# A transformer-like chain on one core: attention of batches 1 to 3 done in pieces between the first expert's steps

## What was changed

Only batch 0's attention and the first four chunks (the first half of F of expert 0) stay ahead of the first step (`attention_first`). `hidden(0)` is followed by chunks 4 and 5. The rest of batch 0, batches 1 to 3, chunks 6 and 7 and the gate logits are split in pieces that need one PSUM bank each (1, 2 or 3) and stand, one to three at a time, between `hidden(i + 1)` and `output(i)` of steps 0 to 17 (`attention_beside(i)` on PE, ACT and DVE).

- The token scores are no longer multiplied: the state scores are copied to SBUF (`s2`) and transposed (`scores_turn`, eight transposes a batch instead of 16 matmuls).
- The gate's weights are finished at step 27 instead of 7. Expert 0's sums are copied unweighted (`add_tile`) and weighted in SBUF beside expert 1's steps (`scale_tile`, 17 instructions).
- `rows_w1` of expert 0 moves from steps 1 to 9 to steps 18 to 21, its `turn`s to 20 and 22, its 24 `states_out` matmuls to step 23, expert 1's chunks from steps 16 to 24 to steps 24 to 30 (two of them at 25 and at 28).
- At the start: `st_bd` is cleared by DVE, the states come by four DMAs instead of sixteen, the first three `w1` chunks by ACT's queue; the low parts of the first four `w1` chunks are made by GpSimd; half of the first eight chunks' products are copied out by DVE (`keep_sw`).
- `load_sw` runs three quarters ahead instead of four, `load_w1` three chunks instead of four.

```diff
     def chunk_steps(e):
-        return [16, 17, 18, 19, 21, 22, 23, 24] if e == 0 else [11, 13, 15, 17, 20, 22, 24, 26]
+        return [24, 25, 25, 26, 28, 28, 29, 30] if e == 0 else [11, 13, 15, 17, 20, 22, 24, 26]
...
-    FIRST_CHUNK_STEPS = [1, 2, 3, 4, 6, 7, 8, 9]
-    FIRST_TURN_STEPS = [5, 10]
+    LOGITS_STEP = 18
+    FIRST_CHUNK_STEPS = [18, 18, 19, 19, 20, 20, 21, 21]
+    FIRST_TURN_STEPS = [20, 22]
...
     # PE
+            def scores_turn(b, k, bank):
+                for v in range(2):
+                    for g in range(G):
+                        j = 2 * k + v
+                        last = tr(PS[:, bank, v * 256 + g * P:v * 256 + (g + 1) * P], s2[:, g, j * P:(j + 1) * P], ident[:, :])
+                last.then_inc(s1_done, 1)
...
+            def attention_beside(i):
+                if i == 0:
+                    pe.wait_ge(sw_out[0], 5)
+                    pe.wait_ge(sw_out[1], 5)
+                    states_chunk(6, 2)
+                    pe.wait_ge(xT_ready, 8)
+                    states_scores(1, 0, 1)
...
+                elif i == 3:
+                    pe.wait_ge(sub_done, 3)
+                    states_weights_turn(0, 1, 1)
+                    pe.wait_ge(x_loaded[2], 16 * J)
+                    pe.wait_ge(sub_done, 4)
+                    x_turn(2, 0, 2)
+                    pe.wait_ge(a2T_ready, 1)
+                    x_turn(2, 1, 3)
...
+            attention_first()
             hidden(0)
-            gate_transposes()
+            pe.wait_ge(sw_out[0], 4)
+            pe.wait_ge(sw_out[1], 4)
+            states_chunk(4, 2)
+            pe.wait_ge(xT_ready, 8)
+            states_chunk(5, 6)
             for i in range(STEPS):
                 e = i // XS
                 if i + 1 < STEPS:
                     hidden(i + 1)
+                attention_beside(i)
+                if i == LOGITS_STEP:
+                    gate_transposes()
...
     # POOL
-            step(pool.memset(st_bd[:, :, :], 0.0))
...
+            for m in range(CD):
+                pool.wait_ge(w1_hi, m + 1)
+                pool.tensor_tensor(w1l[:, m % 2, :], w1raw[:, m % W1_RING, :], w1h[:, m % 2, :].bitcast(F32),
+                                   ALU.subtract).then_inc(w1_lo, 1)
...
     # DVE
             def add_tile(e, t, bank):
                 weight = prob[:, t, e:e + 1]
                 if e == 0:
-                    return V.tensor_scalar(acc[:, t, :], PS[:, bank, :], weight, None, ALU.mult)
+                    return V.tensor_copy(acc[:, t, :], PS[:, bank, :])
+                if e == 1:
+                    dve.wait_ge(acc_scaled, SCALE_ORDER.index(t) + 1)
...
+            def scale_tile(t):
+                dve.wait_ge(*((acc_done, t + 1) if t < XT else (ysum_added, 1)))
+                V.tensor_scalar(acc[:, t, :], acc[:, t, :], prob[:, t, 0:1], None, ALU.mult).then_inc(acc_scaled, 1)
```

More of the change, by code:

```diff
@@ L569, in states_read, with x_turn @@
-            def states_read(b):
-                pe.wait_ge(a2T_ready, b + 1)
-                if b + 1 < B:
-                    pe.wait_ge(sub_done, b + 2)
-                else:
-                    pe.wait_ge(sr_lo, b)
-                if b == 0:
-                    pe.wait_ge(gates_loaded, 48)
+            def x_turn(b, c, bank):
+                for j in range(J):
+                    last = tr(PS[:, bank, j * P:(j + 1) * P], x_in[:, (b + 2) % 3, j, c * P:(c + 1) * P], ident[:, :])
+                last.then_inc(xT_done, 1)
@@ new lines, in states_scores @@
+            def states_scores(b, g, bank):
+                for u in range(2):
+                    last = mm(PS[u * 64:(u + 1) * 64, bank, :], stT_bd[:, b * CD + 2 * g + u, :], xT[:, 2 * g + u, :],
+                              start=True, stop=True)
+                last.then_inc(s2_done, 1)
+            def scores_turn(b, k, bank):
[4 more added lines that the diff above has]
+                last.then_inc(s1_done, 1)
@@ new lines, in weights_turn, with states_weights_turn @@
+            def weights_turn(b, g, bank):
+                for j in range(J):
+                    last = tr(PS[:, bank, j * P:(j + 1) * P], a1[:, j * 256 + g * P:j * 256 + (g + 1) * P], ident[:, :])
+                last.then_inc(a1T_done, 1)
+            def states_weights_turn(b, k, bank):
+                for v in range(2):
+                    for g in range(G):
+                        j = 2 * k + v
+                        last = tr(PS[:, bank, v * 256 + g * P:v * 256 + (g + 1) * P], a2[:, g, j * P:(j + 1) * P], ident[:, :])
+                last.then_inc(a2T_done, 1)
@@ L577, in states_read @@
+            def states_read(b, bank):
+                if b == 0:
                     for k in range(PAIRS):
@@ L897, in exps @@
-            def exps(b):
-                act.wait_ge(sub_done, b + 1)
-                A(a1[:, b % 2, :], a1[:, b % 2, :], ACT.Exp, scale=SCALE).then_inc(exp1_done, 1)
+                dst = st_bd[r * NS:(r + 1) * NS, :, :].rearrange("n (k u) m -> n k u m", u=2)
+                src = state.rearrange("b (g r) n d -> r n (b g) d", r=4)[r]
+                act.dma_start(dst[:, :, r // 2, (r % 2) * DH:(r % 2 + 1) * DH], src).then_inc(state_loaded, 16)
+            for m in range(W1_RING):
+                e, half, c = chunk_of(m)
+                act.dma_start(w1raw[:, m, :], w1[e, c * P:(c + 1) * P, half * BANK:(half + 1) * BANK]).then_inc(w1_loaded[m], 16)
@@ L1019, in copy_x2T @@
                 A(x2T[:, k % 2, :], PS[:, 2, :], ACT.Copy).then_inc(x2T_ready, 1)
-            for i in range(1, STEPS):
+            for i in range(STEPS):
                 e, ls = i // XS, i % XS
@@ L1276, in _ @@
                     low_h(i + 1)
-                if i % 2 == 0 and i // 2 + 2 < E * QUARTERS:
-                    low_sw(i // 2 + 2)
+                q = sw_at(i)
+                if q is not None:
+                    low_sw(q)
                 if sum_at(i):
```

875 lines of the change are left out of this document (566 added, 309 removed).

## The computation

```python
def _attn_ref(x, state):            # x: 4 batches, 8 heads, 512 tokens, 64;  state: 4, 8, 32, 64
    scores = scale * np.matmul(x, state.transpose(0, 1, 3, 2))
    a = softmax(scores);  xread = np.matmul(a, state)        # tokens read the states
    scores2 = scale * np.matmul(state, x.transpose(0, 1, 3, 2))
    a2 = softmax(scores2); sread = np.matmul(a2, x)          # states read the tokens
    return np.concatenate([xread, sread], axis=2)            # 544 rows per batch, 2304 in all

def _moe_ref(x, w_gate, w1, w2):    # D = 512, E = 8 experts, F = 1024
    P = np.exp(x @ w_gate - max)
    for _ in range(8):              # rows and columns normalised in turn
        P /= P.sum(1, keepdims=True) + 1e-09
        P /= P.sum(0, keepdims=True) + 1e-09
        P *= N / E
    for e in range(E):              # every row goes through every expert
        out += P[:, e:e + 1] * (np.maximum(x @ w1[e], 0.0) @ w2[e])
```

## Baseline

| | before |
|---|---|
| median of three runs | 1636.04 us |
| profiled execution, its own time | 1636.03 us |
| its span, first to last instruction | 1634.3 us |
| mean granted TensorE clock | 0.976 of full |
| PE, DVE, ACT, POOL busy | 1573.4, 620.6, 514.6, 50.9 us |
| first `hidden` matmul starts | 109.56 us |

### Its profile

One profiled execution on the slowest core, in us unless ns is written; L12 is line 12 of the kernel. 1 busy time (PEld: TensorE's weight loads), 2 busy tenths in 40 slices (PEclk: granted clock), 3 DMA queues, 4 the chain that ended last, 5 costly groups with the idle time before them and its releaser, 6 DMA issues.

```text
span 1634.3 us, 20591 instructions
## 1 busy us (share of the span) xinstructions
PE 1573.4 (96%) x7384; PEld 1276.1 (78%) x7385; DVE 620.6 (38%) x975; ACT 514.6 (31%) x857; POOL 50.9 (3%) x70
## 2 busy tenths in 40 slices
PE   6889999999999999999999999999999996999997
PEld 5767878877887787788778877887888885888885
DVE  3548334233433433352334234333432226536221
ACT  3452243133223322341333234223322222435121
POOL 0000000000000000000000000000000001121110
PEclk8879999999999999999999999999999996999999
DMA  6342144033313421341233124212301224344110
GB/s 136 104 143 90 49 138 116 20 104 107 87 40 101 124 57 55 103 128 27 88 100 110 31 86 131 70 58 79 103 26 28 95 99 159 129 159 140 39 43 13
DMA packets 112101, 143.59 MB, mean 88 GB/s; under 512 B 33232, under 2 KB 66000, under 8 KB 112016
## 3 DMA queue, kind: packets, MB, share of 16 engines
q1 hardware_dynamic: 107536, 132.48, 26.4%
q0 software_dynamic: 3200, 9.70, 1.9%
q10 hardware_dynamic: 1280, 0.26, 0.1%
HBM read 99.93 MB, written 43.25 MB: 88 GB/s over the span
## 4 chain that ended last, share of the span: by engine, by line
PE 92%; DVE 3%; ACT 2%; DMA 1%; issue 1%; POOL 0%; SPq 0%; DVEq 0%; ACTq 0%; POOLq 0%
PE PS L685 15%; PE PS L686 14%; PE PS L687 14%; PE PS L671 7%; PE PS L673 7%; PE PS L672 7%; PE PS L593 4%; PE PS L815 2%; PE PS L838 2%; PE PS L816 2%; PE PS L817 2%; PE PS L839 2%; PE PS L840 2%; PE PS L583 1%; PE PS L546 1%; PE PS L825 1%
## 5 line engine op out<-in xcount | busy, mean ns | idle before, releaser
L685 PE MATMUL PS<-w2h,hTh 128*128 128x512 f32 x1024 | 407.5, 398 | 1.3 <-DVE acc L1205 1.3
L686 PE MATMUL PS<-w2l,hTh 128*128 128x512 f32 x1024 | 400.0, 391 | 0.0
L687 PE MATMUL PS<-w2h,hTl 128*128 128x512 f32 x1024 | 399.4, 390 | 0.0
L1193 DVE SCALAR_TENSOR_TENSOR hTl<-PS,hTh 128x512 fp32r<-128x512 f32 x256 | 177.1, 692 | 583.6 <-ACT hTh L955 583.2
L955 ACT ACTIVATE hTh<-PS 128x512 fp32r<-128x512 f32 x256 | 153.1, 598 | 677.0 <-PE PS L673 677.0
L685 PEld LDWEIGHTS PS<-w2h,hTh 128*128 128x128 f32 x1024 | 192.6, 188 | 60.3 <-DVE hTl L1193 20.6
L687 PEld LDWEIGHTS PS<-w2h,hTl 128*128 128x128 f32 x1024 | 192.6, 188 | 40.6
L686 PEld LDWEIGHTS PS<-w2l,hTh 128*128 128x128 f32 x1024 | 192.7, 188 | 37.4
L671 PE MATMUL PS<-aTh,swh 128*128 128x512 f32 x512 | 202.3, 395 | 7.5 <-DVE swl L1189 6.1
L673 PE MATMUL PS<-aTh,swl 128*128 128x512 f32 x512 | 200.6, 392 | 0.0
L672 PE MATMUL PS<-aTl,swh 128*128 128x512 f32 x512 | 200.6, 392 | 0.0
(11 more groups left out here) (216 smaller groups left out, 1592.1 us busy)
## 6 DMA issues: line engine op xcount, KB each, us to landing
sw_rows<-swout SPq DMA_DIRECT2D x128, 256.0 KB, 2.4
swraw<-sw_rows SPq DMA_DIRECT2D x512, 64.0 KB, 2.2
raw<-in_moe_w SPq DMA_DIRECT2D x10, 2048.0 KB, 8.5
w1raw<-in_moe_w SPq DMA_DIRECT2D x72, 256.0 KB, 3.3
w2raw<-in_moe_w SPq DMA_DIRECT2D x64, 256.0 KB, 2.7
x_in<-in_x SPq DMA_DIRECT2D x16, 256.0 KB, 4.6
x_rows<-acc SPq DMA_DIRECT2D x16, 256.0 KB, 2.7
xg<-x_rows,src_row POOLq DMA_INDIRECT x20, 3.8
```

The costliest lines, as they stand in the source:

```text
L685: mm(PS[:, 4 + j, :], hTh[:, i % 2, ts], w2h[:, fc, :], start=(fc == 0), stop=False)
L686: mm(PS[:, 4 + j, :], hTh[:, i % 2, ts], w2l[:, fc, :], start=False, stop=False)
L687: last = mm(PS[:, 4 + j, :], hTl[:, i % 2, ts], w2h[:, fc, :], start=False, stop=(fc == CF - 1))
L1193: V.scalar_tensor_tensor(out=hTl[:, i % 2, :], in0=PS[:, 0, :], scalar=0.0, in1=hTh[:, i % 2, :].bitcast(F32), op0=ALU.max, op1=ALU.subtra ...
```

## A guess before measuring

PE, busy 96%, was taken as the bound. Start 37, kept loop 1524.7, moved work 43.4, waits 4, doubled chunks 2 and clock 3 gave a 1614.1 us span, so 1616 us; own range 1609 to 1622, outer 1604 to 1632.

## On the chip

The edit saved 0.87% of the run time.

The changed kernel takes 1622.1 us (median of four, 1619.15 to 1622.58); the kernel before took 1635.13 beside it (median of four, 1633.01 to 1638.3). The ratio is 0.9913 with an interval of 0.9892 to 0.9934: 13 us faster, where 20 were forecast. The time lies 0.1 us above the forecast's own range of 1609 to 1622 us, and inside the outer one of 1604 to 1632. The profiled execution took 1622.05 us for a span of 1620.3.

The account below looks back on a forecast made before the run.

Parts of the forecast that it names:

- the clock: In the new early steps: one more stretch of 6 us at half clock, costing 3 us.
- the waits: PE's waits for pieces beside steps 0 to 18: 4 us, from 0 up to 1.5 us at each of 19 steps.
- the start: Path up to hidden(0): it starts at 37 us instead of 109.6, bounds 34 and 43.
- the signs named: Including hidden(0) near 37 us, steps 0 to 18 in 125 to 130 us, mean clock above 0.9 from 50 us.
- matmul work: PE work moved from ahead of hidden(0) into the loop, at full-clock prices: 43.4 us, none of it hidden.
- The third quarter: Needed at step 3 behind chunk 7 of step 1: a 9.1 us chain against 9.3 us of PE work.
- most hand-overs are a copy or two, well covered: Between pieces beside the loop: copies of 0.6 to 0.7 us, covered by 4.1 us of output and hidden.
- doubled chunks: Steps 25 and 28: the second chunk waits for ACT's copies, 1 us each, 2 us in all, bounds 0 and 4.
- the normalising rounds: DVE's rounds at steps 20 to 27: no difference to before, bounds -3 and +6 us.
- The clock stays down beside the loop: Rival: waits between pieces keep the lower clock, 30 us lost instead of 3, 1643 us, slower; chance 0.08.
- Waits at most steps: Rival: 1 us of wait at each of 19 steps, 1631 us, or 1640 at 1.5 us; chance 0.20.
- All covered: Rival: no waits and no extra low clock beside the loop, 1607 us; chance 0.12.

Follow-up runs that it names:

- e6: Both queue orders (w1 chunk 8 before x; token sums before low part) on the changed kernel, first two w1 low parts on VectorE instead of GpSimd: 1610.01 us, single time.
- e2: Changed kernel with batch 1's token sums before the fourth quarter's low part on VectorE in step 3: 1613.8 us, ratio 0.9852 to the kernel before.
- e1: Changed kernel with SyncE loading w1 chunk 8 before batch 2's x instead of behind it: 1619.19 us, ratio 0.9885 to the kernel before.
- e3: Changed kernel with both the order edits of e1 and e2: 1612.38 us, ratio 0.9843 to the kernel before.
- e5: e3 with the start reordered: w2 loads behind batch 1's x, product stores in a row, earlier product copies on VectorE and ScalarE: 1608.55 us, ratio 0.9821.
- e9: e3 with 6 unread float32 filling matmuls in TensorE's wait ahead of hidden(0): 1611.68 us, ratio 0.9837 to the kernel before.
- e4: Changed kernel with token scores multiplied again, 16 matmuls a batch instead of eight transposes: 1632.36 us, ratio 0.9974 to the kernel before.
- e12: e5 with the first two w1 low parts on VectorE and 5 unread filling matmuls ahead of hidden(0): 1613.53 us, ratio 0.9828 to the kernel before.
- e8: e5 with 10 unread filling matmuls ahead of hidden(0): 1610.06 us, ratio 0.9828 to the kernel before.
- e7: e3 with 14 unread float32 filling matmuls in TensorE's wait ahead of hidden(0): 1614.8 us, ratio 0.9857 to the kernel before.

## Afterwards

### Why the forecast was right, and where its sizes were off

**In short.** The mechanism held, and 13 of the 20 us came; 1622.1 is just past the end of the forecast's own range. The missing us are terms of the sum that were too small: the clock, the waits and the start. Of the signs named, `hidden(0)` came as said (38.99). Steps 0 to 18 took 137 us (43.5 to 180.5) instead of 125 to 130, the mean clock from 50 to 100 us was 0.83 instead of above 0.9 (0.92 from 50 to 160), and expert 1 is shifted by 15 us instead of 20.

**Right: where the time comes from.** The stretch of 26 to 104 us at a clock of 0.80 is gone, the loop starts 70.6 us earlier, and 55.3 of it are given back by the work in the loop. 43.3 us of matmul work against 43.4: pricing each moved group at its full-clock row held to within what the clock's rounding leaves open, since PE is the bound and hides none of it.

**Right: the way to hidden(0), 2 us late.** 38.99 within 34 to 43. The states landed at 9.8 instead of 8.5, and the first 32 transposes took 3.64 and 2.59 us instead of 1.97 twice; the earlier trace rows had 3.65 for the first sixteen, and the sum took the row of the later ones. The state scores ended at 19.1 instead of 16, and all but 1 us of that was made up until the last chunk. The low parts by POOL cost 1.27 each (17.31 to 18.58 the first), near the 1.1 chosen between 0.45 and 2.2; what no row of before could show is that they also add 1.1 us to DVE's state parts (e6). The chain from the last chunk (28.0) to `hidden(0)` took 11.0 us instead of 9.1, and the loss is all ahead of the loads: they are issued from 34.26, 6.2 us behind the last chunk, against 4.5 before (100.4 to 104.89).

**Right: nobody else became the bound.** DVE 39%, ACT 32%; 1020 of 1020 us busy from 280 on; the 17 `scale_tile` and the copies are free.

**Mis-sized: the clock, +5.5 instead of +3, and in the changed kernel's steps 4 and 5.** The step took "one more stretch of 6 us". There were three: 3 us after `hidden(0)`, 3.4 from 55.6, and 13.7 from 76 to 90. In the last PE was busy for 13, so that it alone lost some 6.5 us, and e2 removes it by removing one wait of 3.1 us. The gap itself was within the price of waits; its follow-up was not.

**Mis-sized and mis-placed: the waits beside the loop.** In steps 0 to 18 PE was idle for 7.3 us where 4 were forecast ("about 6" in the list of signs), at other places than said. The third quarter, named as tight, wasn't waited for, since PE came 3.4 us late through the wait ahead of it; it shows as 1.3 in e1 and e3. `sub_done` cost 0.6. The two that came are of kinds that "most hand-overs are a copy or two, well covered" had passed over: a load queued behind four issues on SP, and on DVE a part that waits for ACT standing ahead of one that doesn't. Both were to be read in the order of the changed kernel's queues, had each instruction behind a wait been followed, as was done for PE. The steps after 18 gave most of it back: doubled chunks cost 0.7 instead of 2 (`L600 <- ACT swout`), and the normalising rounds 1.3 instead of the 2.8 of before, priced at no difference.

**Not foreseen, and small:** the tail behind expert 7's sums, 1.4 us longer. It varies by 5 us between kernels whose edits all lie in the first 150 us, so this is no effect of the change that the runs can show.

**The rivals.** "The clock stays down beside the loop" is refuted in its size (from 92 us up to 1300 it is 1.00) but right in its mechanism: one 3 us wait was followed by 13.7 us at the lower level, in the changed kernel as after 104 us before. "Waits at most steps" didn't come: two of 3 us, the others at most 0.7. "All covered" (1607) didn't come either; e5 comes near it with 1608.55, by other means: without both waits, and with an earlier start.

### What to carry to other kernels

When work is moved beside a loop of the bound engine, its matmuls can be priced from their full-clock rows (here 43.4 us forecast, 43.3 left over by the sum); what has to be searched is each in-order queue of the *other* engines for an instruction that waits and stands ahead of one that doesn't. A wait of about 3 us of TensorE can count for more than itself: price it with a stretch at the lower clock behind it as well (here 3.1 us of waiting cost 8.2, though a wait of 3.4 in e9 cost only itself). After such a wait is removed, look at once for the next chain (here the store and load of a quarter), since a faster clock ahead of it only lengthens the wait for it, as in e9. And read one profile's difference of a mark against what varies without an edit: here the lower level around `hidden(0)`, worth up to 1.6 us.

### What the runs showed of the hardware

- After a wait of 3.10 us PE ran at its lower level (1.2 GHz) for 13.7 us. It came back at 89.9, 2.5 us after `output`'s matmuls of 512 columns had begun; up to them it had run transposes, gate products and `states_read`. e1 (3.0) and e4 (3.1) show the same at this place, 7.09 us for `states_read`. With matmuls of 512 columns behind the wait the lower level lasted 3.4 us in four profiles (waits of 3.41 in the changed kernel, 3.13 in e2, 3.22 in e12, 2.25 in e8); after e4's wait of 2.33 and e9's of 3.44 it didn't come. So the length of the wait alone doesn't decide it, and no run tells what does. e9's window:

```profile
64.00:68.00 4.00, 2.99 (x19) 1.00 0.78 212
```

- The Trainium skill ("TensorE: Matmul & The Clock Gate", section "HAM oscillation — how this bites in real kernels") says that waits for data can throw a kernel back to the lower clock again and again; these rows agree in kind, with the exceptions of e4's 2.33 and e9's 3.44.
- A subtraction of two SBUF tiles of 128x512 took GpSimd 1.27 us against VectorE's 0.69. By the Trainium skill (GPSIMD Engine Reference, section "4.1 Engine selection") it is about twice as slow; the trace agrees (1.84). Beside it VectorE's subtraction of two SBUF tiles of 64x512 took 1.70 instead of 0.69, while GpSimd's own time stayed the same and VectorE's instructions with an input in PSUM kept theirs. The same page (section "1. Specifications") says that the two share their SBUF interfaces, with contention for VectorE's instructions with two SBUF inputs; the changed kernel and e6 together agree.
- A float32 matmul of 128x128 by 512 columns took 0.87 us at full clock (e7, 14 in 12.25 us).
